# Attention of batches 1 to 3 laid step by step into the chunks of MLP groups 0 to 3

## The diff under test

Only batch 0 (12 steps, and 8 of now 32 weight pieces of half the size) still comes ahead of the MLP. The 12 steps of batch 1 go into the chunks of group 0, and 8 steps each into groups 1, 2 and 3, from chunk 6 on: `step_at` says which step belongs to a chunk. In such a chunk TensorE has the step's scores ahead of `up` or in its middle, the transposes in the middle of `up` or between the tiles of `down`, and the product with v of two steps back behind `down`. ScalarE and VectorE have the step's work ahead of the gate's. The steps have one PSUM bank each for scores, transposed probabilities and outputs, where there were two. The other 24 weight pieces are loaded and split in the chunks of group 0. The writes of zeros (`out` and the pads of the expert rows) move from SyncE behind attention to ScalarE, one per chunk of group 0. `xT` is a ring of two batches. The gate is h * (tanh(0.851 h) + 1) * 0.5 in place of h * sigmoid(1.702 h), so that the function table with the exponential serves both. The routing's chunks are rearranged, and loops of attention are unrolled.

```diff
+RING = 2 * S
+STEPS_A = UNITS * GROUPS
+HEAD_UNITS = PAIRS
+HEAD = HEAD_UNITS * GROUPS
+RUNS = {0: (HEAD, 24, 0), 1: (24, 32, 6), 2: (32, 40, 6), 3: (40, 48, 6)}
+JOBS = 2 * FC
+HEAD_JOBS = 2 * HEAD_UNITS
...
+def step_at(g, c):
+    if g not in RUNS:
+        return None
+    lo, hi, first = RUNS[g]
+    n = lo + c - first
+    return n if lo <= n <= hi + 2 else None
...
+def prob_of(n):
+    return n % 3 if n < HEAD else n % 2
...
+def w_jobs_of(c):
+    if c < HEAD_JOBS:
+        return HEAD_JOBS + 2 * c, HEAD_JOBS + 2 * c + 1
+    return (2 * HEAD_JOBS + c,)
...
-        xT = x_space.enter_context(nc.sbuf_tensor("xT", [P, DC, N], F32))
+        def sx(name, shape):
+            return x_space.enter_context(nc.sbuf_tensor(name, shape, F32))
+        xT = sx("xT", [P, DC, RING])
...
+        def s_bank(n):
+            return banks[2 + n % 2] if n < HEAD else banks[5]
+        def pt_bank(n):
+            return banks[4 + n % 2] if n < HEAD else banks[6]
+        def o_bank(n):
+            return banks[6 + n % 2] if n < HEAD else banks[7]
+        def tr_bank(u, batch):
+            return banks[batch % 2] if u <= HEAD_UNITS else banks[6 - batch % 2]
...
+            def step_loads(n):
+                u, m = divmod(n, GROUPS)
+                if m == 0 and HEAD_UNITS + 2 <= u + 1 < UNITS:
+                    load_k(u + 1)
+                if m == 1 and u > HEAD_UNITS:
+                    load_v(u)
+                if m == 2 and u + 2 < UNITS:
+                    load_q(u + 2)
...
+            for c in range(FC):
+                for j in w_jobs_of(c):
+                    load_w(j)
+                if HEAD + c < RUNS[0][1]:
+                    step_loads(HEAD + c)
+            for n in range(RUNS[0][1], STEPS_A):
+                step_loads(n)
+            sp.wait_ge(o_copied, STEPS_A)
...
+            def low_of_w(j):
+                pool.wait_ge(raw_high, j + 1)
+                nc.gpsimd.tensor_tensor(w_dst(j, 1), w_src(j), w_dst(j, 0).bitcast(F32), ALU.subtract).then_inc(raw_low, 1)
...
+            for g in range(NG):
+                for c in range(FC):
+                    n = step_at(g, c)
+                    if n is not None and n < RUNS[g][1]:
+                        norm(n)
+                    if g == 0:
+                        for j in w_jobs_of(c):
+                            low_of_w(j)
+                    if g - 1 in RUNS and g in RUNS and 9 <= c < 9 + GT:
+                        scatter_x2(g - 1, (c - 9) * KEPT, KEPT)
...
+            def high_of_w(j):
+                act.wait_ge(raw_loaded[j % 2], j // 2 * 16 + 16)
+                nc.scalar.activation(w_dst(j, 0), w_src(j), ACT.Copy).then_inc(raw_high, 1)
...
+            def step_first(g, c):
+                n = step_at(g, c)
+                if n is None:
+                    return
+                lo, hi, _ = RUNS[g]
+                u, m = divmod(n, GROUPS)
+                if n < hi:
+                    if m == 0 and u > HEAD_UNITS:
+                        turned(u, 2)
+                    exps(n)
+                if m == 2 and lo < n <= hi:
+                    copy_pT(n - 1)
+            def step_last(g, c):
+                n = step_at(g, c)
+                if n is None:
+                    return
+                lo, hi, _ = RUNS[g]
+                u, m = divmod(n, GROUPS)
+                if m < 2 and lo < n <= hi:
+                    copy_pT(n - 1)
+                if m == 2 and n < hi and u + 1 < UNITS:
+                    turned(u + 1, 0)
...
+            def zero(i):
+                if i == 0:
+                    act.wait_ge(zeros_set, 1)
+                if i < 6:
+                    nc.scalar.dma_start(out_v[i], x2[:, 0:1, 0:DM].to_broadcast([P, TILES // 6, DM])).then_inc(out_zeroed, 16)
+                else:
+                    nc.scalar.dma_start(pads[i - 6], x2[:, 0:1, :].to_broadcast([P, SR // P, RW])).then_inc(out_zeroed, 16)
...
-                    if c == 0 and isinstance(g, int) and g == 0:
-                        act.wait_ge(o_copied, UNITS * GROUPS)
+                    if g == 0:
+                        act.wait_ge(scored, HEAD)
+                        act.wait_ge(o_copied, c * GROUPS + 2)
+                    elif c == 0:
+                        act.wait_ge(o_copied, (2 if g < 3 else 3 if g == 3 else 4) * HEAD)
                     after(act, hidden, g * FC)
-                    nc.scalar.activation(xs[:, 0, c], xT[:, c, bass.ds(g * TG, TG)], ACT.Copy).then_inc(xs_high, 1)
+                    nc.scalar.activation(xs[:, 0, c], xT[:, c, at:at + TG], ACT.Copy).then_inc(xs_high, 1)
...
-                nc.scalar.activation(gs[c % 2][:, 0], gate[c % 2][:], ACT.Copy).then_inc(g_high, 1)
+                nc.scalar.activation(gs[c % 2][:, 0], gate[c % 2][:], ACT.Copy, scale=0.5).then_inc(g_high, 1)
...
                     if c == 1 and not first:
                         copy_y(g - 1, 0)
                         copy_y(g - 1, 2)
+                    if c == 3 and not first:
+                        copy_x2T(g - 1, 0)
+                        copy_x2T(g - 1, 1)
+                    if c == 4 and not first:
+                        copy_x2T(g - 1, 2)
+                    step_first(g, c)
                     act.wait_ge(hidden, n + 1)
                     after(act, g_low, n - 1)
-                    nc.scalar.activation(gate[c % 2][:], h_ps[c % 2][:, 0:TG], ACT.Sigmoid, scale=1.702).then_inc(sigmoided, 1)
+                    nc.scalar.activation(gate[c % 2][:], h_ps[c % 2][:, 0:TG], ACT.Tanh, scale=0.851).then_inc(gate_tanh, 1)
                     if c < FC - 1:
                         high_of_gate(n, c)
-                    if 3 <= c < 3 + GT and not first:
-                        copy_x2T(g - 1, c - 3)
-                    if c == 7 and not first:
+                    step_last(g, c)
+                    if g == 0:
+                        for j in w_jobs_of(c):
+                            high_of_w(j)
+                        if 1 <= c < 1 + ZEROED:
+                            zero(c - 1)
+                    if c == 6 and not first:
                         nc.scalar.preload_act_table_set("natural_log_exp_and_others")
                         soften(g - 1)
-                        nc.scalar.preload_act_table(ACT.Sigmoid)
-                    if c == 8 and not first:
-                        nc.scalar.preload_act_table_set("natural_log_exp_and_others")
+                        nc.scalar.preload_act_table_set("exp_and_others")
+                    if c == 7 and not first:
...
+            def step_first(g, c):
+                n = step_at(g, c)
+                if n is None:
+                    return
+                lo, hi, _ = RUNS[g]
+                u, m = divmod(n, GROUPS)
+                if n < hi:
+                    if m == 0 and u > HEAD_UNITS:
+                        turned(u, 3)
+                    mask_scores(n)
+                if n >= lo + 3:
+                    copy_o(n - 3)
+                if c == FC - 1 and n == hi + 1:
+                    copy_o(hi - 1)
+                if n < hi:
+                    invert(n)
+            def step_last(g, c):
+                n = step_at(g, c)
+                if n is None:
+                    return
+                u, m = divmod(n, GROUPS)
+                if m == 2 and n < RUNS[g][1] and u + 1 < UNITS:
+                    turned(u + 1, 1)
...
-                nc.vector.tensor_tensor(gs[c % 2][:, 1], gate[c % 2][:], gs[c % 2][:, 0].bitcast(F32),
-                                        ALU.subtract).then_inc(g_low, 1)
+                nc.vector.scalar_tensor_tensor(out=gs[c % 2][:, 1], in0=gate[c % 2][:], scalar=0.5, in1=gs[c % 2][:, 0].bitcast(F32),
+                                               op0=ALU.mult, op1=ALU.subtract).then_inc(g_low, 1)
...
-                    dve.wait_ge(sigmoided, n + 1)
-                    nc.vector.tensor_tensor(gate[c % 2][:], h_ps[c % 2][:, 0:TG], gate[c % 2][:], ALU.mult).then_inc(gated, 1)
-                    if not first:
-                        if c == 6:
-                            soften(g - 1)
-                        if c == 7:
-                            choose(g - 1)
-                        if c == 8:
-                            assign(g - 1)
-                        if c == 9:
-                            weigh(g - 1)
-                        if c == 10:
-                            place(g - 1)
+                    if c == 5 and not first:
+                        soften(g - 1)
+                    if c == 8 and not first:
+                        place(g - 1)
+                    step_first(g, c)
+                    dve.wait_ge(gate_tanh, n + 1)
+                    nc.vector.scalar_tensor_tensor(out=gate[c % 2][:], in0=gate[c % 2][:], scalar=1.0, in1=h_ps[c % 2][:, 0:TG],
+                                                   op0=ALU.add, op1=ALU.mult).then_inc(gated, 1)
...
+                    step_last(g, c)
+                    if not first:
```

(261 more changed lines are left out.)

291 lines of the change are left out of this document (118 added, 173 removed).

## The program it belongs to

```python
# q, k, v: (4 batches, 8 heads, 576, 64)
scores = scale * np.matmul(q, k.transpose(0, 1, 3, 2))
mask = (rel >= 0) & (rel < 64)
attn = softmax(np.where(mask, scores, -1e9))
x = heads_joined(np.matmul(attn, v))              # (2304, 512)

h = x @ w_in                                      # (2304, 2048)
x = (h * (1.0 / (1.0 + np.exp(-1.702 * h)))) @ w_out

noisy = x @ w_gate + np.log1p(np.exp(x @ w_noise)) * noise
# softmax over the two highest of 8 experts, then
for e in range(8):
    h = np.maximum(x[mask_e] @ w1[e], 0.0)        # (rows, 1024)
    out[mask_e] += weight[mask_e] * (h @ w2[e])
```

## Where the time went without the edit

| | before |
|---|---|
| time, median of 3 runs | 1078.31 us (1071.07 to 1081.25) |
| profiled execution: its own time / its span | 1077.74 us / 1076.0 us |
| TensorE busy | 1003.4 us (93%) |
| VectorE, ScalarE, GpSimd busy | 478.8, 418.4, 204.0 us |
| granted TensorE clock, mean | 0.97 |
| first matmul of the MLP (L1489) | at 176.63 us |
| first matmul of the experts (L1581) | at 599.49 us |

### One profiled run, no edit

The page is one execution under the profiler, slowest core; times in us unless marked ns, Lnnn a source line. Parts: engine busy times, 40 slices in busy tenths (PEclk is TensorE's granted clock), DMA queues, the critical chain, the costliest instruction groups (busy, mean ns, idle before and its releaser), DMA issues.

```text
span 1076.0 us, 17252 instructions
## 1 busy us (share of the span) xinstructions
PE 1003.4 (93%) x5952; PEld 905.3 (84%) x5952; DVE 478.8 (44%) x1199; ACT 418.4 (39%) x983; POOL 204.0 (19%) x209
## 2 busy tenths in 40 slices
PE   6676777999999999999999998999999999999994
PEld 5666666999999999899999887999999999999993
DVE  3566675232332332423355356545454545454311
ACT  4677675222432434334345322433333233333110
POOL 3444454000010200201102021203030303030301
PEclk9888898999999999999999998999999999999998
DMA  6667766920010100100022244745354544544111
GB/s 148 148 156 172 169 160 196 388 83 1 11 51 1 61 1 1 61 1 27 36 72 104 84 149 127 191 129 173 105 180 110 161 133 142 153 135 123 61 30 48
DMA packets 171822, 115.19 MB, mean 107 GB/s; under 512 B 90111, under 2 KB 147455, under 8 KB 171744
## 3 DMA queue, kind: packets, MB, share of 16 engines
q1 hardware_dynamic: 162864, 86.78, 29.6%
q0 software_dynamic: 8880, 27.43, 7.5%
HBM read 80.39 MB, written 35.75 MB: 108 GB/s over the span
## 4 chain that ended last, share of the span: by engine, by line
PE 84%; DMA 4%; issue 3%; DVE 2%; ACT 2%; SPq 2%; POOL 2%; ACTq 0%; POOLq 0%; DVEq 0%
PE bank L1581 20%; PE bank L1610 20%; PE bank L1489 19%; PE bank L1504 19%; DMA w_raw<-moe_w_in 3%; PE bank L1426 2%; PE bank L1525 1%; POOL W L659 1%; PE bank L1411 1%; PE bank L1434 1%; ACT qT L773 1%; PE bank L1448 1%; PE bank L1518 1%; ACT prob L785 1%; DVE mx L994 0%
## 5 line engine op out<-in xcount | busy, mean ns | idle before, releaser
L1610 PE MATMUL bank<-We,hs 128*128 128x512 f32 x960 | 233.8, 394 | 1.1 <-DVE hs L1163 1.1
L1581 PE MATMUL bank<-xe,We 128*128 128x320 f32 (+1 forms) x1440 | 229.4, 314 | 0.0
L1581 PEld LDWEIGHTS bank<-xe,We 128*128 128x128 f32 x1440 | 219.3, 188 | 8.5 <-issue 0.2
L1489 PE MATMUL bank<-xs,W 128*128 128x384 f32 x1152 | 221.2, 341 | 1.7 <-DVE xs L1047 1.7
L1504 PE MATMUL bank<-W,gs 128*128 128x512 f32 x864 | 214.1, 393 | 0.0
L1489 PEld LDWEIGHTS bank<-xs,W 128*128 128x128 f32 x1152 | 204.5, 190 | 6.9 <-issue 1.9
L1610 PEld LDWEIGHTS bank<-We,hs 128*128 128x128 f32 x960 | 178.7, 190 | 35.6 <-issue 1.4
L1504 PEld LDWEIGHTS bank<-W,gs 128*128 128x128 f32 x864 | 160.8, 188 | 29.6
L880 ACT ACTIVATE hs<-bank 128x320 fp32r<-128x320 f32 (+2 forms) x128 | 55.3, 436 | 270.9 <-PE bank L1581 266.2
L1163 DVE SCALAR_TENSOR_TENSOR hs<-bank,hs 128x320 fp32r<-128x320 f32 (+2 forms) x128 | 62.3, 490 | 219.2 <-ACT hs L880 219.1
L1226 DVE TENSOR_TENSOR gate<-bank,gate 128x384 f32<-128x384 f32 x96 | 53.4, 556 | 139.6 <-ACT gate L898 139.4
(11 more groups left out here) (164 smaller groups left out, 816.0 us busy)
## 6 DMA issues: line engine op xcount, KB each, us to landing
raw<-moe_w SPq DMA_DIRECT2D x128, 256.0 KB, 3.1
x_by_expert<-x SPq DMA_DIRECT2D x8, 1320.0 KB, 15.9
xg<-x_by_expert SPq DMA_DIRECT2D x160, 64.0 KB, 2.5
q_raw<-q SPq DMA_DIRECT2D x32, 144.0 KB, 2.9
k_raw<-k SPq DMA_DIRECT2D x32, 144.0 KB, 4.2
out<-x SPq DMA_DIRECT2D x6, 768.0 KB, 7.3
v_even<-v SPq DMA_DIRECT2D x32, 128.0 KB, 2.6
v_odd<-v SPq DMA_DIRECT2D x32, 128.0 KB, 2.7
```

The costliest lines, as they stand in the source:

```text
L1489: ins = nc.tensor.matmul(h_ps[c % 2][:, 0:TG], w_in_s[:, wl, c, d], xs[:, xl, d], start=(d == 0 and wl + xl == 0), stop=(d == DC - 1 and x ...
L1581: ins = nc.tensor.matmul(h_bank(k, c, h)[:, 0:w], entry(max(k, 0), c, 0, wl)[:, d * P:(d + 1) * P], x[:, xl, d, h * w:(h + 1) * w], start= ...
L1610: ins = nc.tensor.matmul(ye_ps[SMALL if k == 0 else t][:], h_buf(k, c, hl)[:, t * P:(t + 1) * P], entry(max(k, 0), c, 1, wl), start=(c == ...
```

## Forecast, written ahead of the run

The prediction took attention in the front as bound by waits between engines, and the MLP by TensorE, busy without a gap. Its sum was 1078 - 123 + 73 + 8 = 1036 us, range 1014 to 1062.

## On the chip

Run time went up by 2.7%.

| | before | after |
|---|---|---|
| time, median of 5 runs each | 1074.55 us (1071.07 to 1081.25) | 1101.78 us (1099.81 to 1106.97) |
| ratio to before | | 1.0267 (95% interval 1.0235 to 1.0299) |
| profiled execution: its own time / its span | 1077.74 / 1076.0 us | 1106.97 / 1105.1 us |
| ahead of the MLP's first matmul | 176.63 us | 57.93 us |
| MLP | 422.86 us | 568.03 us |

The change makes the kernel 2.7% slower. The front became shorter by 118.70 us, the MLP longer by 145.17 us, and the rest by 2.63 us: together the 29.1 us between the two spans. The profiled execution of the changed kernel is the slowest of its five, so these rows show somewhat more than the 27.2 us between the medians.

A forecast was written before the change was run, and what follows sets the result against it.

The forecast's parts named there:

- The front: Attention ahead of the MLP: 36 of 48 steps leave it, at about 3.4 us each, about 123 us less.
- The work of the steps on TensorE: In the MLP: TensorE's work for 36 added steps, 2.0 us per step, adds 73 us in all.
- The new waits: In the MLP, groups 0 to 3: serial work on ScalarE and VectorE adds an estimated 8 us of waits.
- The way to the other side: MLP: gate held up 1.5 us more in 36 chunks, late weights stretch group 0 by 10 us; about 1093 us; slower 0.08.
- The stages behind: The stages behind the MLP: not touched by the change, no term in the sum.

## Review

### Why the prediction was wrong

The main cause of the measured outcome is TensorE waiting inside the MLP. In the kernel before it never stood still there (422.86 us busy of 422.86); in the changed one it is idle for 50.9 us, and works at a lower clock behind the longer waits (0.95 in the mean, 0.50 behind the longest, 0.99 in the kernel before). Two waits make most of it: for the routing's rank matmuls, moved ahead of chunk 8 (20.6 us of idle time in five groups), and for the loads of v into a single buffer (12.0 us). With the rank matmuls put late again the kernel took 1083.77 us, with the later loads of v left out 1085.54 us, with both 1067.88 us, 0.4% under the kernel before instead of 2.7% over it. The prediction's sum had the kernel 42 us faster, and the profiled execution is 29 us longer: of these 71 us the front makes 4, the MLP 64 and the experts 3.

- **The front.** Forecast: 36 steps less, about 123 us. Measured: the MLP begins 118.7 us earlier. Right.
- **The work of the steps on TensorE.** Forecast: 2.0 us per step, 73 us. Right in size: an undisturbed chunk with a step takes 5.87 us instead of 4.19, which with the transposes of q and k makes 2.0 us per step. TensorE's busy time grew by 94.3 us, but with the rank matmuls late and the v loads left out it was 78.5 us for the same matmuls; the other 15.8 us were slow clock in these two profiled executions.
- **The new waits.** This is the step that failed: "I estimate 8 us of new waits, spread over groups 0 to 3". They were 50.9 us of idle time, in all six groups, and 12 to 16 us of slow clock beside them, which the sum had no term for. The estimate came from busy shares (VectorE and ScalarE some 4 us in a chunk of 6 us). Such a share says how much an engine works, not where in its order the one instruction stands that TensorE needs next.
- **What was in the diff and not priced.** The sum had nothing for the routing's rearranged chunks, though the rank matmuls had moved by more than a chunk in TensorE's order, from behind chunk 9 to ahead of chunk 8, while the last part of the choice of experts that they need had moved by only one chunk on VectorE, to behind the gate of chunk 7. In groups 4 and 5, without a step of attention, this alone cost 12.65 us. It had nothing for the second buffer of v either, which is gone from the fifth unit on: issue and landing of five loads (5.3 us in the unit of the longest wait) then have to fit into one chunk of about 6 us, and at the longest wait into a part of one.
- **The way to the other side.** The prediction named ScalarE and VectorE holding up the gate, and late weight pieces in group 0, with 1093 us. For the rank wait the engines and their order were right, the place was not: what stood behind the gate was the routing, no `down` matmul waited for the gate, and none of TensorE's waits was for a weight piece. The wait for v is of neither kind. The chance of slower, 0.08, was far too small for a change that puts three engines' work into a stretch in which every wait is paid.
- **The stages behind.** Forecast: untouched. Measured: 479.14 us against 476.51.

The rest of the idle time is of the same kind: with the two waits away, ten waits of 1.1 to 1.6 us were left ahead of the key transposes, which need the copies of the turned queries by ScalarE and VectorE. Moving ScalarE's copy ahead of the gate's high part gained nothing (1067.31 us); moving VectorE's twin copy too brought 1058.98 us. That kernel still has 19.4 us of idle time in the MLP, half of it (9.7 us) in waits for the copy of the transposed probabilities; what would take that away was not tried. Nor was a real second buffer for v: its loads were left out instead. Why the change put the ranks so early (logits, ranks and the steps' outputs share a PSUM bank) is read from the code, and not shown by a run; they could come later, in groups 4 and 5 as late as before, with nothing changed but their place and that of the step on VectorE that reads them.

### What to carry to other kernels

Where an engine is busy without a gap, work laid into its stretch costs its own time and every wait that comes with it. Price the waits one by one: for each instruction added or moved there, find the last thing that it needs, the engine that makes it, and what stands ahead of it in that engine's order, also for work that moves only to make room. A buffer that drops from two to one can turn a hidden load into a wait: here issue plus landing took 5.3 us, and TensorE waited 12.0 us in six places where it had not waited before. When a wait ends with a pair of producers, moving one of them may change little more than the name in the profile.

### What the runs showed of the hardware

- Waits cost more than their length. The longest wait for the rank matmuls, 7.29 us in group 5, left TensorE at a granted clock of 0.50, and the `up` behind it took 3.58 us instead of 2.10. The many waits of about 1.1 us did not: with the rank and v waits away, 28.8 us of idle time were left in the MLP and the mean clock was 0.99.
- Float32 matmuls of attention among the MLP's matmuls cost what they had cost in the front, 2.0 us per step (1.68 in an undisturbed chunk and 0.31 for the transposes of q and k); no price for switching was seen.
- Function tables: in group 5 of the changed kernel ScalarE loads one in 1.28 us (from 579.17), and the exponential begins at 580.46, 0.01 us after its end. The Trainium skill, page "ScalarE: Activation LUTs", section "What ACT_TABLE_LOAD costs", gives about 1283 ns for the load, which agrees, and about 1380 ns more for a drain, which this stretch does not show; here the measurement decides.
